# Fewer discarded matmuls, another split of the halo loads, a third hidden buffer and a reordered softmax at the start of a fused kernel

**Trace summary.** How to read it: one execution, slowest core, us unless ns; L and a number is a source line. 1 busy time by engine, 2 the same in 40 slices (tenths; PEclk the granted TensorE clock), 3 DMA queues, 4 the chain that set the end, 5 groups by cost and what they waited for, 6 DMA issues and landing times.

```text
span 1186.7 us, 26200 instructions
## 1 busy us (share of the span) xinstructions
PE 1181.1 (100%) x10435; PEld 1048.5 (88%) x10435; DVE 877.1 (74%) x1338; ACT 635.5 (54%) x1107; POOL 44.9 (4%) x42
## 2 busy tenths in 40 slices
PE   9999999999999999999999999999999999999998
PEld 8798888899888988889888998889988899898987
DVE  7888777967768677786867868677686776864565
ACT  5657546365463645546455464554636446364564
POOL 6331000000000000000000000000000000000000
PEclk9999999999999999999999999999999999999999
DMA  5412030020301103020020200203002030100000
GB/s 170 160 41 65 1 79 1 15 66 1 78 1 21 58 3 77 1 56 23 6 74 1 77 3 11 69 1 78 2 14 66 1 78 1 21 26 2 13 9 20
DMA packets 78009, 44.29 MB, mean 37 GB/s; under 512 B 54364, under 2 KB 70236, under 8 KB 77784
## 3 DMA queue, kind: packets, MB, share of 16 engines
q1 hardware_dynamic: 77580, 42.33, 13.3%
q10 hardware_dynamic: 332, 0.49, 0.1%
HBM read 30.99 MB, written 11.80 MB: 36 GB/s over the span
## 4 chain that ended last, share of the span: by engine, by line
PE 97%; DVE 2%; ACT 0%; issue 0%
PE up_pair L1070 35%; PE acc L1085 24%; PE up_pair L1076 18%; PE acc L1092 16%; PE up_pair L1444 1%; DVE hid_lo L894 1%; DVE hidden L886 1%; PE acc L1450 0%; PE acc L1381 0%; PE acc L1382 0%; PE acc L1388 0%; PE acc L1383 0%; PE acc L1389 0%; DVE acc L823 0%; PE acc L1070 0%
## 5 line engine op out<-in xcount | busy, mean ns | idle before, releaser
L1070 PE MATMUL up_pair<-in_hi,up_hi 64*128 64x512 f32 x1268 | 348.8, 388 | 0.5 <-DVE hidden L886 0.4
L1070 PE MATMUL up_pair<-in_hi,up_lo 64*128 64x512 f32 x1268 | 347.7, 386 | 0.0
L1070 PE MATMUL up_pair<-in_lo,up_hi 64*128 64x512 f32 x1268 | 347.7, 386 | 0.0
L1085 PE MATMUL acc<-hid_lo,dn_hi 64*128 64x512 f32 x862 | 332.9, 386 | 0.0
L1085 PE MATMUL acc<-hid_hi,dn_hi 64*128 64x512 f32 x862 | 332.9, 386 | 0.0
L1092 PE MATMUL acc<-hid_lo,dn_tail 64*128 64x512 f32 x862 | 332.9, 386 | 0.0
L1092 PE MATMUL acc<-hid_hi,dn_tail 64*128 64x512 f32 x862 | 332.8, 386 | 0.0
L1085 PE MATMUL acc<-hid_hi,dn_lo 64*128 64x512 f32 x862 | 332.8, 386 | 0.0
L894 DVE TENSOR_TENSOR hid_lo<-hidden,hid_hi 128x512 fp32r<-128x512 f32 x443 | 309.7, 699 | 2.3 <-ACT hid_hi L585 1.5
L889 DVE SCALAR_TENSOR_TENSOR hidden<-hidden,up_pair 128x512 f32<-128x512 f32 x250 | 171.6, 687 | 184.5 <-ACT hidden L578 184.5
L578 ACT ACTIVATE hidden<-up_pair,half_col 128x512 f32<-128x512 f32 x250 | 172.0, 688 | 210.1 <-DVE hid_lo L894 147.5
(11 more groups left out here) (157 smaller groups left out, 1434.2 us busy)
## 6 DMA issues: line engine op xcount, KB each, us to landing
window<-in_x_dram SPq DMA_DIRECT2D x14, 960.0 KB, 5.3
out_dram<-out_rows SPq DMA_DIRECT2D x360, 16.0 KB, 1.5
turned_dram<-in_turned SPq DMA_DIRECT2D x56, 96.0 KB, 4.6
out_main<-turned_dram SPq DMA_DIRECT2D x14, 256.0 KB, 2.9
in_tail<-turned_dram SPq DMA_DIRECT2D x28, 128.0 KB, 3.1
stage<-in_moe_w_out_dram SPq DMA_DIRECT2D x7, 384.0 KB, 3.9
taps<-in_weight_gen_dram SPq DMA_DIRECT2D x1, 1568.0 KB, 7.5
stage<-in_moe_w_in_dram SPq DMA_DIRECT2D x4, 256.0 KB, 4.5
```

The lines of the kernel that those rows point to most:

```text
L1070: return nc.tensor.matmul(dst[:, :], w[lane[half], col:col + P], a[lane[half], :], start=first and product == 0, stop=False)
L1085: return nc.tensor.matmul(acc[y][0], w[lane[half], k, :], a[lane[half], n % RING, :], start=half == LOW and product == 0 and k == 0, stop= ...
```

**Starting point.**

- Time, median of 3 runs: 1188.49 us (1187.75 to 1188.78)
- Profiled execution: its own time / its span: 1188.53 us / 1186.7 us
- TensorE (PE) busy: 1181.1 us, 100%
- VectorE / ScalarE / GpSimd busy: 877.1 / 635.5 / 44.9 us
- Chain that ended last: PE 97%, DVE 2%
- Granted TensorE clock, all 40 slices: 9 (90% of full speed or more)

**Task.**

```python
w = exp(weight_gen - max(weight_gen, -1)); w = w / (sum(w, -1) + 1e-9)
x_pad = concatenate([zeros((B, 6, D)), x], axis=1)          # B, S, D = 2, 4096, 192
x = einsum('bshk,bskhg->bshg', w, unfold(x_pad))            # 8 heads x 7 taps, group 24
x = x.reshape(8192, 192)
h = silu(x @ w_gate) * (x @ w_val)                          # 192 -> 1536
x = h @ w_out                                               # 1536 -> 192
h = x @ w_in                                                # 192 -> 2048
return (h * clip(h + 3, 0, 6) / 6) @ w_out2                 # 2048 -> 192
```

**Patch.**

- The discarded matmuls with `ident`: 4 (`WARM_SLOTS` 2), issued behind the wait for the normalised taps, in place of 16 ahead of it and 8 behind it.
- The halo rows: both 48-row parts of the near and far halves go by SyncE's queue, the 15-row parts by ScalarE's; before, the near half went by ScalarE's and the far half by SyncE's.
- In period 0 the activated tiles rotate over three buffers, `out_main` the third, and ScalarE's wait goes one tile further back.
- Block 1's early softmax: maxima go to PSUM (`up_pair[1]`), with a wait of TensorE on `s_shifted` for it; the exponentials move ahead of the tail's high split; two convolution operations stand ahead of the tail's low split; one more (5 instead of 4) is done before period 0's tiles.

```diff
-WARM_SLOTS = 8
+WARM_SLOTS = 2
...
             if fixed(i, BLOCKS) and n >= N1:
                 return prod_even[:, 0:COLS] if n % 3 == 2 else hidden[:, n % 3, :]
+            if fixed(i, 0):
+                return out_main[:, :] if n % 3 == 2 else hidden[:, n % 3, :]
             return hidden[:, n % 2, :]
...
                 for e in range(B):
-                    for some in halo_rows:
-                        sp.dma_start(*halo_part(e, some, 0)).then_inc(s_halo_far, 16)
+                    sp.dma_start(*halo_part(e, halo_rows[0], HALO // 2)).then_inc(s_halo_near, 16)
+                for e in range(B):
+                    sp.dma_start(*halo_part(e, halo_rows[0], 0)).then_inc(s_halo_far, 16)
...
-                if fixed(i, BLOCKS) and n > N1 + 1:
-                    act.wait_ge(s_hid_lo, g - 2)
+                if fixed(i, BLOCKS) and n > N1 + 1 or fixed(i, 0):
+                    wait(act, s_hid_lo, g - 2)
                 else:
                     wait(act, s_hid_lo, g - 1)
...
             for e in range(B):
-                for some in halo_rows:
-                    act.dma_start(*halo_part(e, some, HALO // 2)).then_inc(s_halo_near, 16)
+                act.dma_start(*halo_part(e, halo_rows[1], HALO // 2)).then_inc(s_halo_near, 16)
+            for e in range(B):
+                act.dma_start(*halo_part(e, halo_rows[1], 0)).then_inc(s_halo_far, 16)
             act.wait_ge(s_shifted, 1)
             exponentials(0, TAPS)
             for q in range(3):
                 weight_hi(q)
-            input1_hi_banks(0)
-            weight_hi(3)
+            input1_hi_main(0)
             act.wait_ge(s_shifted, 2)
             exponentials(TAPS, 2 * TAPS)
+            input1_hi_tail(0)
+            weight_hi(3)
...
+            def shift_early1():
+
+                most = up_pair[1][:, :, SUMS + TAPS2:]
+                v = heads_all[:, HEADS:2 * HEADS, :].rearrange("p (a h) k -> p a h k", a=2)
+                dve.wait_ge(s_taps_next, 16)
+                nc.vector.tensor_reduce(most, v, AX_X, ALU.max).then_inc(s_tap_max, 1)
+                dve.wait_ge(s_tap_max, 2)
+                nc.vector.tensor_tensor(v, v, most.unsqueeze(3).to_broadcast([P, 2, HEADS // 2, K]), ALU.subtract
+                                        ).then_inc(s_shifted, 1)
...
-            conv1_gaps = [(0, 1), (4, 0), (4, 1), (5, 1), (6, 0), (6, 1), (7, 0), (7, 1), (8, 0), (8, 1), (9, 0), (9, 1),
+            conv1_gaps = [(0, 1), (4, 1), (5, 1), (6, 0), (6, 1), (7, 0), (7, 1), (8, 0), (8, 1), (9, 0), (9, 1),
                           (N1 - 2, 0)]
...
             conv_block0()
-            shift_early(1)
-            shift_early_sub(1)
-            input1_lo_banks(0)
+            shift_early1()
+            input1_lo_main(0)
             dve.wait_ge(s_exp, 2)
-            for k in range(CONV_OPS - len(conv1_gaps)):
+            for k in range(2):
+                early_conv_op(1, k)
+            input1_lo_tail(0)
+            for k in range(2, CONV_OPS - len(conv1_gaps)):
                 early_conv_op(1, k)
...
                     for at in (0, 1):
+                        if product == 0 and at == 1:
+                            pe.wait_ge(s_shifted, 2)
...
             pe.wait_ge(s_const, 1)
+            pe.wait_ge(s_norm0, 4)
             keep_warm(WARM_SLOTS, ident)
-            pe.wait_ge(s_norm0, 4)
-            keep_warm(WARM_SLOTS // 2, ident)
             turn_products0()
```

More of the change, by code:

```diff
@@ L589, in exponentials_rest, with input1_hi_main, input1_hi_tail @@
                 exponentials(rest[part] * K, rest[part + 1] * K)
-            def input1_hi_banks(b):
+            def input1_hi_main(b):
                 act.wait_ge(s_in_main, b + 1)
                 nc.scalar.copy(by_lane(inp[1]["hi"][:, :]), main_banks(b)).then_inc(s_in1_hi, 1)
+            def input1_hi_tail(b):
                 act.wait_ge(s_in_banks, b + 1)
@@ L661, in period @@
                     round_hi(i, N1 - 1)
-                    input1_hi_banks(1)
+                    input1_hi_main(1)
+                    input1_hi_tail(1)
                     act.wait_ge(s_shifted, 3)
@@ L737, in normalise, with shift_early2, shift_early2_sub @@
                 return nc.vector.tensor_tensor(w, w, denom[:, :].unsqueeze(2).to_broadcast([P, HEADS, K]), ALU.mult)
[L739 to L748, removed]
+            def shift_early1():
[6 more added lines that the diff above has]
+                                        ).then_inc(s_shifted, 1)
+            def shift_early2():
+                dve.wait_ge(s_taps_rest, 16)
+                shift_max(2 * HEADS, 3 * HEADS)
+            def shift_early2_sub():
+                dve.wait_ge(s_tap_max, 3)
+                shift_sub(2 * HEADS, 3 * HEADS).then_inc(s_shifted, 1)
             def conv_block0():
@@ L895, in tile_lo, with input1_lo_main @@
                                         as_f32(hid_hi[:, n % RING, :]), ALU.subtract).then_inc(s_hid_lo, 1)
-            def input1_lo_banks(b):
+            def input1_lo_main(b):
                 dve.wait_ge(s_in1_hi, 2 * b + (1 if b == 0 else 2))
@@ L900, in input1_lo_banks, with input1_lo_tail @@
                                         by_lane(as_f32(inp[1]["hi"][:, :])), ALU.subtract).then_inc(s_in1_lo, 1)
+            def input1_lo_tail(b):
                 dve.wait_ge(s_in1_hi, 2 * b + 2)
@@ L958, in between @@
                     elif (n, slot) == (N1 - 2, 1):
-                        shift_early(2)
+                        shift_early2()
                     elif (n, slot) == (N1 - 1, 1):
-                        shift_early_sub(2)
+                        shift_early2_sub()
                     return
@@ L1024, in period @@
                     tile_lo(i, N1 - 1)
-                    input1_lo_banks(1)
+                    input1_lo_main(1)
+                    input1_lo_tail(1)
                     sum_tail(0)
```

**Forecast.** TensorE, busy from about 16 us on, sets the end: 1.65 us (discarded matmuls) plus 0.4 (halo rows), less 0.4 given back, plus 0.8 (period 0) make 2.4 us, 2.2 kept: 1186.3 us, range 1185.3 to 1187.7 us.

**Effect.** Change in run time: -0.23%.

The changed kernel takes 1185.32 us (median of 12 runs, 1185.23 to 1185.51), the kernel before 1187.99 us in the same comparison (12 runs, 1187.60 to 1188.78). The ratio is 0.9977 with a 95% interval of 0.9968 to 0.9986: 2.67 us or 0.23% less, clear of the noise. The spread shrank too, from 1.2 to 0.3 us. The profiled execution took 1185.39 us with a span of 1183.6 us.

What follows compares the result with a forecast made beforehand.

Steps and rivals of the forecast that it cites:

- the start was bound by TensorE's own discarded work: Before the first up-projections: with 4 discarded matmuls instead of 24, input ready near 13.5 us, 1.65 us gained.
- 0.4 us for halo rows: Start: VectorE waited 0.49 us for halo rows; near parts first in SyncE's queue should save 0.4 us of it.
- the 0.45 us allowed behind the operand: Last turning pass: its main part needs about 0.4 us behind VectorE's operand at 13.05 us, input ready near 13.5 us.
- period 0 had waits that a third buffer removes: Period 0: a third buffer takes out most of ScalarE's 12.3 us wait, which also left VectorE idle.
- One vector operation less in the period: Period 0: one vector operation leaves it, named with the third buffer; TensorE's 0.8 us wait should go.
- the size of the third buffer's gain: Period 0: TensorE's 0.8 us wait for VectorE's last sum should go; only this was counted.
- the second wait (0.4 us): Period 0: TensorE's 0.4 us wait for a hidden product perhaps goes too; none of it counted.
- weights that might come too late: Whole sum: 2.2 us kept of 2.4 us, as weights may arrive just too late for an earlier start.
- the band of 0.2% that was called likeliest: Whole kernel: time within 0.2% of before, chance 0.56; faster by over 0.2% had 0.4.
- what is given back at once: Low tail input: exponentials now ahead of ScalarE's tail copies (0.39 us), so 0.4 us off, 2.0 to 1.6 us.
- the level of before: Whole kernel: the starting time from which 2.2 us was taken to forecast 1186.3 us, 0.19% less.
- The way to the slower side: Turning passes: half-microsecond holes drop the clock from 2.4 to 1.2 GHz, giving 1190.8 us; slower by over 0.2%: chance 0.04.

**Why the gain was foreseen and its size was not.**

**The cause, outright.** The 2.67 us are two gains of about equal size, both of them time in which TensorE was held up. The third buffer in period 0 is worth 1.2 us (without it the changed kernel took 1186.52 us against 1185.32) to 1.4 us (put alone into the kernel before it gave 1186.53 against 1187.97). The rest of the change, which acts on the start, is worth 1.45 us with two buffers (1187.97 against 1186.52). 1.45 and 1.20 give the whole by the way they are taken; the two gains each measured alone, 1.44 and 1.45, sum to 2.89 us, 0.2 us more than the whole, which is as much as medians of different comparisons can tell apart.

**Right in kind, in part by luck in size: the start was bound by TensorE's own discarded work.** The prediction read 1.65 us there, from passes that follow back to back while VectorE's operand lies ready, and 0.4 us for halo rows, 2.0 us in all. The two profiled executions differ by 1.98 us at that place, but by other parts. ScalarE took the turned input 2.11 us behind the end of VectorE's last operand before and 0.76 us behind it after: 1.35 us, not 1.65, as the last pass needed more than the 0.45 us allowed behind the operand. And that operand ended 0.63 us earlier (12.42 against 13.05 us), not 0.4. The two errors cancel.

In medians it is less, 1.45 us for all that acts on the start. The profiled execution of before was a late one: its first up-projection started at 15.80 us, and at 14.71 us in the kernel that had only the third buffer added and the same start. Nor can this gain be split into a share for the matmuls and one for the halo rows, as each needs the other. The fewer discarded matmuls alone, in the kernel before, gave 0.44 us; with all 24 put back, the changed kernel lost 1.12 us and stood 1.39 us under the kernel before, no more than the third buffer alone had given.

**Right: period 0 had waits that a third buffer removes.** ScalarE's 12.3 us of waits for a buffer became waits for TensorE, and TensorE's waits of 0.85 and 0.39 us went. One vector operation less in the period did not do it: with two buffers and that operation moved out, a wait of 0.86 us was there again.

**Wrong: the size of the third buffer's gain.** This is the step that failed. The prediction counted 0.8 us, left the second wait (0.4 us) out, and then held back 0.2 us for weights that might come too late. Both waits went, no weight came late, and the buffer alone measured 1.2 to 1.4 us. The two waits sum to 1.24 us, which was there to be read. With the buffer counted at 0.8 us the forecast, 0.19%, stayed just inside the band of 0.2% that was called likeliest; measured were 0.23%.

**Wrong in its reason, near in its size: what is given back at once.** The prediction took off 0.4 us for a low tail input that would come late, since the exponentials stand ahead of ScalarE's tail copies. That input was ready at 15.14 + 1.38 = 16.52 us and its user started at 16.58, which cost 0.1 us. The lead over the kernel before fell from 1.98 to 1.68 us by 23 us, and most of the rest of that went where VectorE's first gated product (18.30 us) stands behind the convolution operation that was moved ahead of the tiles (17.42 + 0.96 us). Before, that product had followed its Silu at once. With the softmax and that operation as before the kernel took 1185.05 us, 0.1 to 0.3 us less, so they brought nothing that the medians show.

**Wrong: the level of before.** The sum was subtracted from 1188.49 us, a median of three runs, and read from one execution of 1188.53 us. Further runs put the kernel before at 1187.83 to 1187.99 us. Of the 0.98 us between the forecast 1186.3 and the measured 1185.32 us, 0.50 us is this, 0.47 us the gain (2.67 against 2.2). The time lay inside the range, 0.02 us from its lower end.

**The way to the slower side exists, but not in this kernel.** The prediction named a fall of the granted clock to 1.2 GHz after holes between the passes. The changed kernel, whose holes are 0.18 and 0.36 us, never showed it: no run was below a mean clock of 0.999. With the halo queues of before put back, TensorE had a hole of 0.88 us before its second pass, the granted clock was 0.50 from 12 to 18 us in the profiled execution, and that run took 1188.42 us; a second took 1190.27 us. With only the discarded matmuls reduced one run took 1191.76 us at a mean clock of 0.996. So the halo split is worth more than the half microsecond that was read for it: the median cost of the old queues in the changed kernel was 1.23 us, and 1.0 us in the eight runs whose clock did not fall. It also keeps TensorE fed at the point where the discarded matmuls no longer do. The Trainium skill, "TensorE: Matmul & The Clock Gate", section "What's actually happening", says: "the default state is throttled, and activity releases the throttle". The fall after a hole agrees with that. But that the hole was its cause is argued and not shown: in the kernel with only the discarded matmuls reduced, the profiled execution had holes of 0.55, 0.58 and 0.36 us and a granted clock of 1.00 throughout.

**What the reordered softmax was worth.** Nothing that the medians show. Its subtraction fell from 1.37 to 0.39 us while GpSimd split weights beside it; with GpSimd idle it had taken 0.39 us from SBUF too (block 0's, in the kernel before). The Trainium skill, "GPSIMD Engine Reference", section "1. Specifications", says that GpSimd shares its SBUF interfaces with VectorE and contends with VectorE's instructions that have two SBUF inputs; the three durations agree. But TensorE gained nothing by it: its third product, the first to need what VectorE computes behind that subtraction, started 1.04 us behind its first product with the slow subtraction and 1.03 us with the fast one.

**What to carry to other kernels.**

Discarded matmuls that keep TensorE fast are work in its queue: issue as many as fit before the first real operand is ready, and no more (20 too many cost 1.12 us here), and make sure at the same time that the operands behind them come without holes, for the two depend on each other (the discarded matmuls alone gave 0.44 us and a run 3.8 us above the rest; together with the halo queues, with the softmax changed as well, 1.45 us). Where one engine waits many times for a buffer, add up every wait that its chain causes on the engine that sets the end, small ones too. A cheaper instruction that the engine at the limit does not wait for, here 0.98 us off a subtraction, brings nothing, and an operation moved ahead of a chain can hold the chain up where it had run at once, here by some 0.2 us in the profiled execution.

**What the runs showed of the hardware.**

TensorE's matmuls became shorter at a moment that differs between executions of the same instructions: a `spare` matmul fell from 332 to 229 ns between 4.4 and 5.1 us in five of the eight traces and near 4 us in one (the changed kernel with 24 discarded matmuls); where only the discarded matmuls were reduced it came between 5.6 and 6.3 us, and in the kernel before the `ident` matmuls showed it, 417 to 272 ns, near 6.8 us. The granted clock reads 1.00 in these stretches all the same, so the durations of equal matmuls are the better witness there. The Trainium skill, "TensorE: Matmul & The Clock Gate", section "What's actually happening", says that the number of slow matmuls at a kernel's start varies from run to run; these traces agree. What that does to the time depends on whether TensorE's queue bounds the start: with 24 discarded `ident` matmuls the runs spread over 1.2 us (12 runs of the kernel before) and 0.85 us (nine of the ten runs of the changed kernel with them), with 4 and the new halo queues over 0.3 to 0.5 us.

The order of small loads on two queues moved their landing by a good half microsecond: VectorE's second product waited 0.49 to 0.85 us for halo rows in every trace with the old queues and not at all with the new ones. VectorE's first product, which needs other rows of x, waited 0.46 and 0.41 us in one trace of either kind, so the rows' landing also varies from run to run.
